# A Fourier transform and feed-forward kernel: seven slots of 120 rows in place of eight, folds on VectorE and TensorE, and part of the weights transformed ahead of x

### What is the reference?

```python
# x (4, 3008, 256) f32; w_in (256, 2048); w_out (2048, 256)
X = np.fft.fft(x, axis=1)
X = np.fft.fft(X, axis=2)
t = X.real.astype(np.float32).reshape(12032, 256)
h = t @ w_in
g = h * (1.0 / (1.0 + np.exp(-h)))
return (g @ w_out).astype(np.float32)
```

### What was edited?

`GROUPS, SLOTS` goes from 4, 8 to 5, 7: n2 is kept in 35 rows instead of 32, so that the middle row (n2 = 32) has a regular place. A slot has 24 x 5 = 120 rows always, where four slots had 120 and four had 96. `dft47` grows from 6 to 8 tables of 120 x 120. For batch 0, slots are taken in groups of 2, 2, 2 and 1. In the first two groups TensorE forms the last fold by accumulating two products for each output, as before; for the other two VectorE forms it (`corner_x`) and TensorE does one product. Later batches have the fold on POOL as before, and their 47-point products are 512 and 384 columns wide instead of 512 and 512.

The table `fold` and the first quarter of `w_in` are loaded ahead of x and two weight transforms run ahead of the 47-point work; the rest run in another order, four of them behind the first two units of layer 1. `e_mid` is made in two halves. The mid column's 64-point step is one product for all batches and columns, followed by a product with an identity matrix, in place of 12 small products. The row of `o` is no longer cleared by POOL. The host lays the tables and x out to match.

```diff
-GROUPS, SLOTS = 4, 8
-ROWS1 = K1 * GROUPS
-ROWS0 = ROWS1 + K1
+GROUPS, SLOTS = 5, 7
+ROWS = K1 * GROUPS
+N2_ROWS = GROUPS * SLOTS
 XBUF = 4
+PARTS = [(0, 4), (4, SLOTS)]
+FIRST_GROUPS = [(0, 2), (2, 4), (4, 6), (6, 7)]
+FOLDED_BY_PE = 2
+WEIGHTS = [(1, 0), (0, 0), (1, 1), (0, 1), (1, 2), (1, 3), (0, 2), (0, 3)]
+EARLY_WEIGHTS = 4
...
+            def store_um():
+                half, _, read, _ = ring_slot(UM_SLOT)
                 sp.wait_ge(freed[half], read)
-                sp.dma_start(mid_rows[:, w], um[:, w]).then_inc(um_stored, 16)
+                sp.dma_start(mid_rows.rearrange("b m n -> (b m) n"), um[:, :]).then_inc(um_stored, 16)
+            def store_w_mid(half):
+                sp.wait_ge(mid_row_ready, half * 2 + 2)
+                sp.dma_start(w_mid[half * 1024:half * 1024 + 1024].rearrange("(a n) -> a n", a=1),
+                             mid_row[:, half * 2:half * 2 + 2, :].rearrange("a q n -> a (q n)")).then_inc(mid_row_stored, 16)
+            def load_e_mid(half):
+                f = slice(half * FB // 2, half * FB // 2 + FB // 2)
+                sp.wait_ge(mid_row_stored, half * 16 + 16)
+                sp.dma_start(e_mid[:, f], w_mid.rearrange("(f p) -> p f", p=P)[:, f],
+                             allow_slow_non_contiguous=True).then_inc(e_mid_loaded, 16)
...
+            sp.dma_start(fold[:, :, :, :], fold_t).then_inc(fold_loaded, 16)
+            load_win(0)
             load_x(0, 0)
+            load_x(0, 1)
             sp.dma_start(dft47[:, :, :], dft47_t).then_inc(dft47_loaded, 16)
-            for c in range(1, SLOTS):
+            for c in range(2, SLOTS):
                 load_x(0, c)
-            sp.dma_start(fold[:, :, :, :], fold_t).then_inc(fold_loaded, 16)
+            load_win(1)
             sp.dma_start(xm[:, :, :, :], x_mid).then_inc(xm_loaded, 16)
             sp.dma_start(mid47[:, :, :, :], mid47_t).then_inc(mid47_loaded, 16)
-            load_win(0)
-            store_a_first(0)
             sp.dma_start(dft64[:, :, :], dft64_t).then_inc(dft64_loaded, 16)
-            load_win(1)
-            store_a_first(2)
-            load_win(2)
-            store_a_first(4)
-            load_win(3)
-            store_a_first(6)
+            sp.dma_start(ident[:, :], ident_t).then_inc(ident_loaded, 16)
+            for i in range(len(FIRST_GROUPS)):
+                store_a_first(i)
+            store_um()
             load_a(0, 0)
-            sp.wait_ge(mid_row_ready, 4)
-            sp.dma_start(w_mid.rearrange("(a n) -> a n", a=1),
-                         mid_row[:, :, :].rearrange("a q n -> a (q n)")).then_inc(mid_row_stored, 16)
-            sp.wait_ge(mid_row_stored, 16)
-            sp.dma_start(e_mid[:, :], w_mid.rearrange("(f p) -> p f", p=P),
-                         allow_slow_non_contiguous=True).then_inc(e_mid_loaded, 16)
-            store_um(UM_FIRST_SLOT, slice(0, WIDTH[0]))
-            load_wout(0)
+            store_w_mid(0)
             sp.wait_ge(um_stored, 16)
             load_mid(0, 0)
+            load_win(2)
+            load_e_mid(0)
+            load_win(3)
+            load_wout(0)
             load_wout(1)
-            store_um(UM_SLOT, slice(WIDTH[0], COLS))
-            sp.wait_ge(um_stored, 32)
             load_mid(0, 1)
             load_mid(0, 2)
+            store_w_mid(1)
+            load_e_mid(1)
...
-        def even_odd_x(eng, ops, b, c):
-            n = rows(c)
-            eng.wait_ge(xs_ready, b * SLOTS + c + 1)
-            ops.tensor_tensor(xeo[0:n, c % 2, 0], xs[0:n, c % 2, 0:2], xs[0:n, c % 2, 2:4], ALU.add)
-            ops.tensor_tensor(xeo[0:n, c % 2, 1], xs[0:n, c % 2, 0:2], xs[0:n, c % 2, 2:4],
-                              ALU.subtract).then_inc(xeo_ready, 1)
+        def even_odd_x(eng, ops, b, c, n=1):
+            eng.wait_ge(xs_ready, b * SLOTS + c + n)
+            at, to = slice(c % 2, c % 2 + n), slice(c % 4, c % 4 + n)
+            ops.tensor_tensor(xeo[:, to, 0], xs[:, at, 0:2], xs[:, at, 2:4], ALU.add)
+            ops.tensor_tensor(xeo[:, to, 1], xs[:, at, 0:2], xs[:, at, 2:4], ALU.subtract).then_inc(xeo_ready, n)
+        def corner_x(eng, ops, b, c, n=1):
+            eng.wait_ge(xeo_ready, b * SLOTS + c + n)
+            lo, hi = (xeo[:, c % 4:c % 4 + n, :, i, :].rearrange("p i s d -> p s i d") for i in range(2))
+            ops.tensor_tensor(xc[:, 0:2, c:c + n], lo, hi, ALU.add)
+            ops.tensor_tensor(xc[:, 2:4, c:c + n], lo, hi, ALU.subtract).then_inc(xc_ready, n)
...
+            def dft47_table(kind, s, part):
+                return dft47[:, kind * 2 + s + 2 * (kind and part)]
             def dft47_part(b, q, half, used):
                 part, kind = q // 2, q % 2
-                n = rows(part * SLOTS // 2)
+                first, end = PARTS[part]
                 pe.wait_ge(freed[half], used)
-                pe.wait_ge(xc_ready, (b - 1) * SLOTS + part * (SLOTS // 2) + SLOTS // 2)
+                pe.wait_ge(xc_ready, b * SLOTS + end)
                 for s in range(2):
-                    at = kind * 2 + s
-                    last = nc.tensor.matmul(ring[0:ROWS1, half, s, :], dft47[0:n, at],
-                                            xc[part][0:n, at].rearrange("p i d -> p (i d)"),
+                    last = nc.tensor.matmul(ring[0:ROWS, half, s, 0:(end - first) * P], dft47_table(kind, s, part),
+                                            xc[:, kind * 2 + s, first:end].rearrange("p i d -> p (i d)"),
                                             start=True, stop=True)
                 last.then_inc(filled, 1)
...
-            def dft47_first(c, half, used):
-                n = rows(c)
-                pe.wait_ge(xeo_ready, c + 1)
-                if used is not None:
+            def dft47_first(i):
+                half, used, _, _ = ring_slot(GROUP_SLOT[i])
+                first, end = FIRST_GROUPS[i]
+                n = (end - first) * P
+                if GROUP_SLOT[i] >= 2:
                     pe.wait_ge(freed[half], used)
+                pe.wait_ge(xeo_ready if i < FOLDED_BY_PE else xc_ready, end)
                 for kind in range(2):
                     for s in range(2):
-                        at = kind * 2 + s
-                        dst = ring[0:ROWS1, half, 0, at * P:at * P + P]
-                        nc.tensor.matmul(dst, dft47[0:n, at], xeo[0:n, c % 2, s, 0], start=True, stop=False)
-                        last = nc.tensor.matmul(dst, dft47[0:n, at + 2 * kind], xeo[0:n, c % 2, s, 1],
-                                                start=False, stop=True)
+                        dst = ring[0:ROWS, half, kind, s * n:s * n + n]
+                        table = dft47_table(kind, s, int(first >= PARTS[1][0]))
+                        if i < FOLDED_BY_PE:
+                            nc.tensor.matmul(dst, table, xeo[:, first:end, s, 0], start=True, stop=False)
+                            last = nc.tensor.matmul(dst, dft47[:, 6 + s] if kind else table, xeo[:, first:end, s, 1],
+                                                    start=False, stop=True)
+                        else:
+                            last = nc.tensor.matmul(dst, table,
+                                                    xc[:, kind * 2 + s, first:end].rearrange("p i d -> p (i d)"),
+                                                    start=True, stop=True)
                 last.then_inc(filled, 1)
...
-            def transform_weights(parity, banks):
-                for q in banks:
-                    pe.wait_ge(win_loaded[q], 16)
-                    if parity == 0:
-                        pe.wait_ge(eo_lo_ready, q + 1)
-                    for k in range(2):
-                        last = nc.tensor.matmul(acc[:, q, :], fold[:, k, parity, :],
-                                                win[:, k, q * 512:q * 512 + 512], start=k == 0, stop=k == 1)
-                    last.then_inc(eo_done, 1)
+            def transform_weights(t):
+                odd, q = WEIGHTS[t]
+                pe.wait_ge(win_loaded[q], 16)
+                if t >= 4:
+                    pe.wait_ge(eo_lo_ready, t - 4 + 1)
+                for k in range(2):
+                    last = nc.tensor.matmul(acc[:, t % 4, :], fold[:, k, odd, :],
+                                            win[:, k, q * 512:q * 512 + 512], start=k == 0, stop=k == 1)
+                last.then_inc(eo_done, 1)
...
-            def dft64_mid(slot, tiles):
-                half, used, _, _ = ring_slot(slot)
+            def dft64_mid():
+                half, used, _, _ = ring_slot(UT_SLOT)
+                am_half, _, am_read, _ = ring_slot(AM_SLOT)
+                pe.wait_ge(dft64_loaded, 16)
                 pe.wait_ge(freed[half], used)
-                for bank, j in enumerate(tiles):
-                    for i in range(PAIRS):
-                        at, n = pair_columns(j, i)
-                        last = nc.tensor.matmul(ring[0:BATCH, half, bank, at:at + n], am[:, :, j * PAIRS + i],
```

(158 more changed lines are left out.)

148 lines of the change are left out of this document (69 added, 79 removed).

### What did one profiled run look like?

How to read it: one execution, slowest core, us unless ns; L and a number is a source line. 1 busy time by engine, 2 the same in 40 slices (tenths; PEclk the granted TensorE clock), 3 DMA queues, 4 the chain that set the end, 5 groups by cost and what they waited for, 6 DMA issues and landing times.

```text
span 866.2 us, 11289 instructions
## 1 busy us (share of the span) xinstructions
PE 854.1 (99%) x3912; PEld 704.5 (81%) x3912; DVE 435.1 (50%) x660; ACT 435.4 (50%) x474; POOL 558.1 (64%) x321
## 2 busy tenths in 40 slices
PE   6999999999999999999999999999999999999998
PEld 6578878778888888878888887877888888888886
DVE  5375445455555455445545554545545545455552
ACT  2474554554554554555545446455455445545543
POOL 1169978845566996956555897875555555566563
PEclk9999999999999999999999999999999999999999
DMA  9651120030015103012005212003000101000101
GB/s 272 209 143 55 37 89 6 1 121 25 1 51 131 37 19 93 1 50 73 25 0 140 61 37 81 14 0 121 26 1 26 60 0 45 2 1 11 39 1 49
DMA packets 27410, 46.66 MB, mean 54 GB/s; under 512 B 4900, under 2 KB 15880, under 8 KB 27364
## 3 DMA queue, kind: packets, MB, share of 16 engines
q1 hardware_dynamic: 27365, 46.01, 17.7%
HBM read 27.34 MB, written 18.66 MB: 53 GB/s over the span
## 4 chain that ended last, share of the span: by engine, by line
PE 96%; DVE 2%; issue 1%; DMA 0%; ACT 0%; DVEq 0%; ACTq 0%
PE acc L485 20%; PE acc L491 20%; PE acc L487 20%; PE ring L454 10%; PE ring L455 10%; PE ring L456 10%; PE ring L416 2%; PE ring L449 2%; PE acc L505 1%; PE ring L431 1%; PE ring L432 1%; DMA xin<-x_dev 0%; PE ring L531 0%; DVE wo_lo L693 0%; DVE base L708 0%
## 5 line engine op out<-in xcount | busy, mean ns | idle before, releaser
L360 POOL TENSOR_TENSOR g_lo<-g,g_hi 128x1024 fp32r<-128x1024 f32 (+1 forms) x192 | 454.4, 2367 | 271.9 <-ACT g_hi L610 271.8
L608 ACT ACTIVATE g<-h 128x1024 f32<-128x1024 f32 (+1 forms) x192 | 200.5, 1044 | 384.9 <-DVE h L713 384.7
L708 DVE SCALAR_TENSOR_TENSOR base<-u_mid,e_mid,ring 128x512 f32<-128x512 f32 (+1 forms) x192 | 141.3, 736 | 321.2 <-PE ring L456 321.2
L491 PE MATMUL acc<-g_lo,wo_hi 128*128 128x512 f32 (+1 forms) x768 | 297.2, 387 | 0.0
L485 PE MATMUL acc<-g_hi,wo_hi 128*128 128x512 f32 (+1 forms) x768 | 297.1, 387 | 0.0
L487 PE MATMUL acc<-g_hi,wo_lo 128*128 128x512 f32 (+1 forms) x768 | 297.0, 387 | 0.0
L610 ACT ACTIVATE g_hi<-h 128x1024 fp32r<-128x1024 f32 (+1 forms) x192 | 197.1, 1027 | 0.0
L491 PEld LDWEIGHTS acc<-g_lo,wo_hi 128*128 128x128 f32 x768 | 144.5, 188 | 28.2
L485 PEld LDWEIGHTS acc<-g_hi,wo_hi 128*128 128x128 f32 x768 | 144.7, 188 | 27.8
L487 PEld LDWEIGHTS acc<-g_hi,wo_lo 128*128 128x128 f32 x768 | 144.3, 188 | 27.8
L712 DVE TENSOR_TENSOR h<-base,ring 128x512 f32<-128x512 f32 (+1 forms) x192 | 130.0, 677 | 19.4
(11 more groups left out here) (50 smaller groups left out, 471.8 us busy)
## 6 DMA issues: line engine op xcount, KB each, us to landing
xin<-x_dev SPq DMA_DIRECT2D x28, 384.0 KB, 5.0
out_t<-out_sb SPq DMA_DIRECT2D x32, 256.0 KB, 2.2
a_in<-a_scr SPq DMA_DIRECT2D x48, 128.0 KB, 2.3
a_scr<-a_out SPq DMA_DIRECT2D x12, 384.0 KB, 3.0
out_t<-out_sb SPq DMA_DIRECT2D x16, 241.0 KB, 3.6
win<-w_in SPq DMA_DIRECT2D x4, 512.0 KB, 5.9
wout<-w_out SPq DMA_DIRECT2D x2, 1024.0 KB, 6.9
u_mid<-mid_rows SPq DMA_DIRECT2D x8, 256.0 KB, 3.9
```

The lines of the kernel that those rows point to most:

```text
L360: nc.gpsimd.tensor_tensor(g_lo[r % LAG][:, :, 0:WIDTH[j]], g[:, r % 2, :, 0:WIDTH[j]], g_hi[r % LAG][:, :, 0:WIDTH[j]].bitcast(f32), ALU.s ...
L491: last = nc.tensor.matmul(acc[:, a, 0:WIDTH[j]], wo_hi[:, f, w], g_lo[r % LAG][:, s, 0:WIDTH[j]], start=False, stop=f == FB - 1)
L608: nc.scalar.activation(g[:, r % 2, :, 0:WIDTH[j]], h[:, r % 2, :, 0:WIDTH[j]], ACT.Silu)
L708: nc.vector.scalar_tensor_tensor(base[:, r % 2, w], u_mid[j][:, :], e_mid[:, f:f + 1], ring[:, half, 0, w], ALU.mult, ALU.add).then_inc(ba ...
```

### How fast was the old version?

| what | value |
|---|---|
| time, median of 3 executions | 867.55 us (867.49 to 868.56) |
| the profiled execution's own time | 867.98 us |
| its span in the trace | 866.2 us |
| PE busy | 854.1 us (99%), 3912 matmul records |
| PEld busy | 704.5 us (81%) |
| POOL busy | 558.1 us (64%) |
| ACT busy | 435.4 us (50%) |
| DVE busy | 435.1 us (50%) |
| DMA | 46.66 MB, 54 GB/s on average, 272 GB/s in the first fortieth of the span |
| granted TensorE clock | 0.999 of full speed |
| chain that ended last | PE 96%, DVE 2%, issue 1% |

### What was expected?

TensorE was taken to bound the kernel: 867.5 us, less 2.9 us for narrower later products, with the first stage's net about nothing, gives 864.6 us, range 861.0 to 869.0 us.

### Faster or slower?

Slower: a run takes 0.98% more time than it did.

The changed kernel takes 876.48 us (median of 4, 875.21 to 877.80), the kernel before 868.03 us beside it. The ratio is 1.0098, 95% interval 1.0083 to 1.0112: slower by 8.5 us, where 2.9 us less were forecast.

A forecast was written before the change was run, and what follows sets the result against it.

The forecast's parts named there:

- The narrower products of the later batches: Later batches, L416: 12 of 24 products shrink from 512 to 384 columns, 0.24 us each, 2.9 us off TensorE's path.
- The added rows of the table: Products at L416: records take the same time for 96 rows as for 120, so the added rows cost nothing.
- The first stage comes out even: First stage: first unit 4 us earlier, near 36 us, against 3.8 us of weight transforms now behind it; net about nothing.
- Some 17 us less TensorE work in batch 0's 47-point products: First stage, batch 0: fewer, wider products, some 17 us less by L431's records, mostly not gained as TensorE waits for data.
- x by 19.5 us, at the rate of the kernel before: First-stage loads: some 4.7 MB queued up to the last x, at about 268 GB/s, end near 19.5 us.
- The way to the other side: a_scr path, or w_in's last quarter and w_out, 5 to 7 us later than reckoned: about 870.5 us; slower by over 0.2% 0.17.

### Why was the prediction wrong?

The main cause of the 8.5 us: the change took TensorE's work out of the first stage and put data and VectorE's queue in its place as what sets the pace. TensorE, which from 6.5 us on waited at most 0.8 us at a time in the kernel before, now stood 2.1 us for x's folds, 4.6 us for `a_in` and 3.2 us for the fourth unit of layer 1, and in the profiled execution it ran at 1.2 GHz behind each of these waits. Up to the first 47-point product of batch 1 it was idle for 18.5 us in place of 8.3 us, and its work, 99.2 us in a seven-slot version at full clock and 106.6 us before the change, took 106.9 us. With the orders of the loads, the weight transforms and VectorE's splits mended, two instructions put in so that VectorE's loop does not stall, and x loaded in slots of 128 rows, the same seven-slot kernel took 860.7 us, 0.9921 (0.9899 to 0.9942) of the kernel before; with slots of 128 rows the kernel before took 867.6 us. So the loss was not in the seven slots.

- **The narrower products of the later batches, 2.9 us less: right.** The steady part, from the first 47-point product of batch 1 to the last product, is 2.5 us shorter. With the products made 512 columns wide again it took 2.75 us longer. The added rows of the table cost nothing, as forecast: 592 ns for 512 columns in both kernels.
- **The first stage comes out even: wrong, and this is the step that failed.** It was said that `a_in` would be there at 33 us and the first unit would begin at 36 us, which would just pay for two more weight transforms behind it. The 64-point step began at 36.8 us and the first unit at 42.0 us. From the start to the first 47-point product of batch 1 the change lost 10.4 us.
- **Some 17 us less TensorE work in batch 0's 47-point products: wrong.** In the kernel before they took 16.8 us as a whole, from 6.53 to 23.28 us. The records overlap: the busy times of the four groups that they form add up to 27.5 us, so an estimate from them comes out too large. TensorE was busy with them for 10.4 to 12.8 us in the traces of the seven-slot versions, 4.0 to 6.3 us less. The sum of the forecast did not use the 17 us, but they made the first stage look safer than it was.
- **x by 19.5 us, at the rate of the kernel before: wrong.** The rate was read from slots of mostly 96 rows, 262 to 274 GB/s, and carried over to slots of 120 rows, which load at about 245 GB/s; the last one landed at 22.1 us. It was not asked either whether this was what DMA can give: right behind x the same trace had up to 405 GB/s. With 128 rows and no other edit the changed kernel took 871.6 us, 4.9 us less. With `fold` and the first quarter of `w_in` behind x again it took 871.7 us, 4.8 us less. These two savings were not tried together in the changed kernel. In the version with the waits filled and the splits on POOL, x ahead of the weights took 2.0 us off and 128 rows another 3.8 us.
- **The clock was left out.** The forecast counted a wait as its own length. With four useless products in the wait for `a_in` the kernel took 872.6 us, 3.8 us less. From the 64-point step to layer 2 it took 16.2 us, at a granted clock of 1.00; five versions without the fill, whose clock fell to 0.50 there, took 17.4 to 19.6 us.
- **VectorE's queue was left out.** Three quarters of the split of `w_out` stand in it right ahead of the fourth unit, and VectorE waits 1.4 us for ScalarE between them. In the kernel before two quarters stood there, with nothing to wait for, and TensorE waited 0.8 us. The sum of the forecast ended at the first unit, and what follows was taken to be as before. With the last two quarters on POOL, and VectorE's program kept at 559 instructions, the kernel took 871.5 us, 5.0 us less: the wait of 3.2 us and the clock behind it. Layer 2 to the first 47-point product of batch 1 fell from 69.2 to 64.1 us.
- **The way to the other side was named, with too small a chance.** The forecast had it at 870.5 us, by data that land 5 to 7 us late so that layer 2 starts late, and slower by over 0.2% at 0.17. `a_in` was late by 4 us; layer 2 began 7.3 us later than before the change, and clock and queue did the rest, past even the 870.5 us.

The late x, the low clock behind the wait for `a_in` and VectorE's queue each showed 3.8 to 5.0 us when taken away alone. That is more than the loss together with the gain of 2.5 us, so they overlap; that less waiting means less time at the low clock is the likely reason, but no run separates them. The fill on its own cannot tell how much of its 3.8 us was x landing earlier by chance: over the profiled executions with `fold` and the first quarter of `w_in` ahead of x and 120 rows, and without a late quarter in the way, the 64-point step began anywhere from 35.1 to 37.6 us.

### What carries over to other kernels?

When a change takes work from the engine that sets the pace, draw the next chain before counting the gain: here loads, store, load back and VectorE's fixed order stood close behind it. Count a wait of TensorE as the wait plus what may follow at half clock, and put work that is needed anyway into it, with its data asked for in time: two weight transforms in the wait brought the stretch behind it from 19.4 to 13.4 us, but the kernel won only 2.7 us, since the transforms themselves waited 2.0 us for their weights. Compare the steady part apart from the first stage, or a stall at a loop's jump can hide a gain of 5 us whole.

### What did the runs show of the hardware that was not expected?

- **The rows of a load.** x's slots loaded at 262 to 274 GB/s with 96 rows, at 227 to 256 GB/s with 120 (in one execution up to 275) and at 260 to 422 GB/s with 128, with a DMA share of 0.9 or more nearly each time. Rows of 4 KB in all three. The Trainium skill, "DMA: Bandwidth & Descriptors", section "Why a DMA increments its semaphore by 16 and not by 1", says that a transfer is spread over the largest number of engines up to 16 that divides its rows. The share of 0.96 to 0.98 for 120 rows in the changed kernel's trace beside 1.02 to 1.05 for 96 fits 15 and 16 engines, but 120 rows also showed 0.93 and 1.00 in another, so this trace evidence is weak. By the same rule 96 rows use as many engines as 128, and they were far slower; why they were stays open. It was not tried whether it is the rows that are written or x's layout in DRAM.
- **A loop's place in the program.** With VectorE's program two instructions shorter ahead of its loop, each jump back cost VectorE idle times of up to 2.7 and 4.0 us, with a packet of the instruction queue in each, and the steady part 4.8 to 6 us; the medians of three pairs of kernels differ by 3.3, 6.1 and 8.6 us. A semaphore increment put in twice took it away, 750.2 to 744.7 us in the steady part with nothing else changed. A plain no-operation did not: the count of executed instructions is the same with four of them as without.
